# VectorE scales a pair's probabilities before it splits the next pair's queries and keys

### What does this kernel compute?

```python
scores = scale * np.matmul(q, k.transpose(0, 1, 3, 2)) + bias      # 2 x 8 heads, 768 x 768, D = 64
scores = np.where(keep, scores, -1000000000.0)
a = np.exp(scores - np.max(scores, axis=-1, keepdims=True))
a = a / (np.sum(a, axis=-1, keepdims=True) + 1e-09)
x = np.matmul(a, v)                                                # then 1536 x 512
h = x @ w_in; r = np.maximum(h, 0.0); x = (s * (r * r) + b) @ w_out      # d_ff = 2048
h = x @ w_in2; r = np.maximum(h, 0.0); x = (r * r) @ w_out2
```

### Which lines change?

Two calls on VectorE change places in each step that has a pair of heads. `scale_probs` (wait for ScalarE's sums, reciprocal, two scalings) now stands ahead of `split_next` (the cast of the next pair's queries and keys, and the remainder of the queries). No instruction is added or removed; only VectorE's queue changes.

```diff
@@ -1516,10 +1516,10 @@
                     gate_of_last()
                 if pending:
                     split_tile_lo(tile - 1, ps_b)
+                if new:
+                    scale_probs(n, j, ps_s)
                 if new and not is_last_pair(u, g, j):
                     split_next(tile, j)
-                if new:
-                    scale_probs(n, j, ps_s)
                 if is_first(g) and j == (0 if attention else 1) and u:
                     for k in range(KC):
                         split_y_lo(u, k)
```

### What did one profiled run look like?

How to read it: one execution, slowest core, us unless ns; L and a number is a source line. 1 busy time by engine, 2 the same in 40 slices (tenths; PEclk the granted TensorE clock), 3 DMA queues, 4 the chain that set the end, 5 groups by cost and what they waited for, 6 DMA issues and landing times.

```text
span 598.6 us, 11604 instructions
## 1 busy us (share of the span) xinstructions
PE 592.0 (99%) x3485; PEld 509.5 (85%) x3485; DVE 432.5 (72%) x931; ACT 378.4 (63%) x769; POOL 297.1 (50%) x228
## 2 busy tenths in 40 slices
PE   8999999999999999999999999999999999999997
PEld 5788888888888888888888889999898989989896
DVE  6878787878778787755654677667876678866664
ACT  5776666666666666654455468565776656776663
POOL 7247555666655565654555354525343342535341
PEclk9999999999999999999999999999999999999999
DMA  7799733223231311023322300000010000100001
GB/s 191 210 260 261 209 113 103 69 72 91 72 96 54 89 53 37 1 72 109 105 94 83 106 2 2 0 0 1 2 72 0 0 2 1 70 1 2 0 1 70
DMA packets 21137, 41.54 MB, mean 69 GB/s; under 512 B 3041, under 2 KB 11489, under 8 KB 21089
## 3 DMA queue, kind: packets, MB, share of 16 engines
q1 hardware_dynamic: 20368, 40.49, 23.9%
q10 hardware_dynamic: 720, 0.47, 0.3%
HBM read 37.80 MB, written 3.15 MB: 68 GB/s over the span
## 4 chain that ended last, share of the span: by engine, by line
PE 94%; POOL 2%; DVE 1%; issue 1%; DMA 0%; POOLq 0%; ACT 0%; DVEq 0%
PE ps_y L687 15%; PE ps_y L679 14%; PE ps_y L681 14%; PE ps_h L651 7%; PE ps_h L659 7%; PE ps_h L664 7%; PE ps_h L886 4%; PE ps_h L887 4%; PE ps_h L885 4%; PE ps_b L596 3%; PE ps_b L587 2%; PE ps_s L886 2%; PE ps_s L885 2%; PE ps_s L887 2%; PE ps_y L623 1%; PE ps_s L578 1%
## 5 line engine op out<-in xcount | busy, mean ns | idle before, releaser
L679 PE MATMUL ps_y<-g_hi,wout_hi 128*128 128x512 f32 x384 | 150.0, 391 | 0.0
L681 PE MATMUL ps_y<-g_hi,wout_lo 128*128 128x512 f32 x384 | 149.8, 390 | 0.0
L687 PE MATMUL ps_y<-g_lo,wout_hi 128*128 128x512 f32 x384 | 106.4, 397 | 0.0
L1701 POOL TENSOR_TENSOR wout_lo<-w_raw,wout_hi 128x512 fp32r<-128x512 f32 x48 | 64.6, 1345 | 44.8 <-ACT wout_hi L1036 44.8
L1683 POOL TENSOR_TENSOR k_lo<-qk_raw,qk_hi 128x512 fp32r<-128x512 f32 x31 | 46.0, 1483 | 82.1 <-DVE qk_hi L1194 82.1
L679 PEld LDWEIGHTS ps_y<-g_hi,wout_hi 128*128 128x128 f32 x384 | 72.2, 188 | 15.1 <-DVE x_lo L1403 0.5
L681 PEld LDWEIGHTS ps_y<-g_hi,wout_lo 128*128 128x128 f32 x384 | 72.1, 188 | 14.1
L687 PEld LDWEIGHTS ps_y<-g_lo,wout_hi 128*128 128x128 f32 x384 | 69.9, 188 | 12.9
L1695 POOL TENSOR_TENSOR win_parts<-w_raw,win_parts 128x512 fp32r<-128x512 f32 x48 | 69.8, 1454 | 15.1 <-ACT win_parts L929 12.0
L1480 DVE TENSOR_SCALAR g_hi<-square,gate 128x512 fp32r<-128x512 f32 x48 | 50.8, 1059 | 35.8 <-ACT square L1062 34.9
L1116 ACT ACTIVATE relu<-h_sums 128x512 f32<-128x512 f32 x48 | 30.4, 633 | 58.1 <-DVE h_sums L1564 56.0
(11 more groups left out here) (187 smaller groups left out, 1454.6 us busy)
## 6 DMA issues: line engine op xcount, KB each, us to landing
w_raw<-w_in SPq DMA_DIRECT2D x32, 512.0 KB, 4.3
qk_raw<-qk_in SPq DMA_DIRECT2D x62, 192.0 KB, 3.3
values<-v_in SPq DMA_DIRECT2D x40, 132.0 KB, 2.5
out<-staged SPq DMA_DIRECT2D x11, 256.0 KB, 2.1
qk_raw<-lead_in SPq DMA_DIRECT2D x5, 192.0 KB, 3.0
w_raw<-lead_in SPq DMA_DIRECT2D x4, 192.0 KB, 3.6
qk_raw<-lead_in SPq DMA_DIRECT2D x4, 128.0 KB, 2.8
w_raw<-lead_in SPq DMA_DIRECT2D x4, 128.0 KB, 2.8
```

The source lines that it names most:

```text
L679: nc.tensor.matmul(ps_y[:, k, 0:n], wout_hi[:, j % 2, k * P:(k + 1) * P], g, start=bank_read is not None, stop=False)
L681: nc.tensor.matmul(ps_y[:, k, 0:n], wout_lo[:, j % 2, k * P:(k + 1) * P], g, start=False, stop=False)
L687: nc.tensor.matmul(ps_y[:, k, 0:n], wout_hi[:, j % 2, k * P:(k + 1) * P], g_lo[:, j % 2, 0:n], start=False, stop=stop).then_inc(down_done, 1)
L1701: nc.gpsimd.tensor_tensor(wout_lo[:, j % 2], raw[:, CT:], wout_hi[:, j % 2], ALU.subtract).then_inc(wout_lo_done, 1)
```

### How long did it take before?

| | |
|---|---|
| time, median of 3 runs | 600.47 us (600.33 to 600.49) |
| the profiled execution: its own time / its span | 600.44 / 598.6 us |
| busy PE / PEld / DVE / ACT / POOL | 592.0 / 509.5 / 432.5 / 378.4 / 297.1 us |
| granted TensorE clock | 9 tenths or more in all 40 slices |
| chain that ended last | PE 94%, POOL 2%, DVE 1%, issue 1% |
| TensorE's waits from 75 to 360 us | PE ps_b L587 <- DVE work L1239: 0.2 us in all |
| k_lo on GpSimd, L1683 | x31, from 32.7 to 243.2 us; 1271 / 1452 / 1539 ns (least, median, most) |
| gating g_hi on VectorE, L1480 | x48, 50.8 us, mean 1059 ns |

### What did the forecast say?

TensorE was taken as full in the 31 attention steps, so only slack could be lost: 0.1 plus 0.5 us once in each of 8 tiles, 4.8 us. Predicted 605.0 us, slower by 0.75%, range 601.5 to 610.5.

### Faster or slower?

Change in run time: +1.1%.

| | before | after |
|---|---|---|
| time, median | 600.44 us | 606.82 us |
| ratio, 95% interval | | 1.0106 (1.0095 to 1.0118) |
| span of the profiled execution | 598.6 us | 605.0 us |
| busy PE / DVE / ACT / POOL | 592.0 / 432.5 / 378.4 / 297.1 us | 598.6 / 445.9 / 379.5 / 297.6 us |

A forecast was written before the change was run, and what follows sets the result against it.

The forecast's parts named there:

- Nothing can be won by scaling earlier: In the 31 attention steps TensorE is full, waiting 0.2 us in all; transposes needing scaled probabilities already start on time.
- The cast comes 1.4 us later: 1.1 for reciprocal and scaling, 0.3 of new waiting for ScalarE's sums: VectorE waits for the sums until 215.25, then scales; its cast moves from 214.99 to about 216.4.
- VectorE's gating, now under GpSimd's key remainder, may become slower and push that way: Slower VectorE gating could push the loss towards 9 us, the size if every step paid 0.3.
- The scores are 0.1 us late, the second weight remainder 0.5 late, once in a tile: 0.6 us for each of 8 tiles: TensorE stalls on late GpSimd remainders, about once a tile since one stall gives the next deadline room; 4.8 us in all.
- The way to no loss: GpSimd's three instructions get some 0.15 us shorter each, slack just holds, time stays 600.5 us; chance within 0.2%: 0.12.

### Why was the prediction right, and which term of it was off?

The kernel went from 600.44 to 606.82 us. The forecast was 605.0 us, slower, with a range of 601.5 to 610.5. (The sum of its terms, 4.8 us on 600.5, gives 605.3.) The direction and the first step of the mechanism, a later cast that makes GpSimd late, were right. That the sum came near has luck in it: the instruction that caused most of the loss was priced at its old duration, and the waits that carried the forecast turned out not to be what sets the time.

**The main cause.** The scaling now stands ahead of the cast of the next pair's queries and keys, so the cast is late, and with it GpSimd's three remainders: of the keys (`k_lo`) and of the two feed-forward weights (`wout_lo`, `win_lo`). The last of them now lies over VectorE's `g_f`, the float32 copy of the gated block, which takes 1.16 us instead of 0.54 and ends 0.28 us after it. That closes a round of VectorE and GpSimd alone: end of `win_lo`, end of `g_f`, `g_lo`, reciprocal, scaling, cast (2.62 us), then `k_lo`, `wout_lo`, `win_lo` without a pause (4.12 us). It takes 6.74 us, where TensorE has 6.39 us of work to a step. TensorE follows: the scores wait for `k_lo`, and the distance from one pair's scores to the next is 6.76 us. Putting the cast alone back ahead of the scaling brought the time to 599.56 us. Holding back GpSimd's key remainder alone, with VectorE's order untouched, cost 14 us. Cutting `wout_lo` from 512 to 8 columns, so that nothing lies over `g_f`, brought the changed kernel to 601.72 us. Making `win_lo` ahead of `wout_lo`, the same three GpSimd instructions in another order, left it at 606.71 us.

**"Nothing can be won by scaling earlier."** Nearly right, not quite. With the cast in its old place and the scaling earlier, the kernel is 0.96 us faster than before, ratio 0.9984 (0.9974 to 0.9994). It comes from two steps in which the transposes did wait for the scaled probabilities before the change: 0.69 us ahead of the weight load at 44.50 us and 0.62 us ahead of the one at 155.59. Without these waits the first scores start 0.49 us sooner, and the step from 149.99 us takes 6.39 us instead of 6.80. The forecast rested on waits of 0.2 us, read from the matmuls' records from 75 us on; the first step lies ahead of that, and the second wait shows at its full length only on the weight loads.

**"The cast comes 1.4 us later: 1.1 for reciprocal and scaling, 0.3 of new waiting for ScalarE's sums."** The total measures 1.59 us, and its second part is another one. The step that failed here is that all ahead of the scaling would keep its duration. `g_f` went from 0.54 to about 1.15 us in three of four steps, since the later GpSimd queue now has `win_lo` over it. In those 0.61 us the sums come in, so that nothing is waited for. With `wout_lo` 8 columns wide the wait for the sums appears about as forecast (VectorE idle for 0.21 us, the reciprocal 0.29 us later behind `g_lo`), the cast is 1.29 us late, the distance is 6.46 us, and the kernel takes 601.72 us. The same shortening in the kernel before gives 600.55 us, no gain. So the shorter GpSimd queue gives back 5.1 of the 6.4 us. It takes away both the stretching of `g_f` and the lateness of `win_lo`. A run in which only `win_lo` was on time and `g_f` still stretched took 606.71 us, so the stretching suffices for the whole loss; what the late `win_lo` would cost without it was not measured. The other 1.3 us are what the new order still costs in that run, 0.36 of them in the first step, where `wout_lo` stayed wide.

**"VectorE's gating, now under GpSimd's key remainder, may become slower and push that way."** The right worry about the wrong instruction. The gating that runs beside the key remainder, `g_hi`, went from 1.56 to 1.40 us in a typical step. It was under a GpSimd instruction before as well (`wout_lo`), and isn't in the round.

**"The scores are 0.1 us late, the second weight remainder 0.5 late, once in a tile: 0.6 us for each of 8 tiles."** The size for a tile of four steps was near, 0.77 us measured, but by luck, as the division was wrong. The waits for the weight remainder `win_lo` are 5.9 us in the trace, 17 times 0.35 us, and look like the cause. With `win_lo` made ahead of `wout_lo` they are gone, and the kernel still takes 606.71 us: the scores wait 10.9 us in all instead of 7.3, and the distance stays at 6.75. The forecast also took it that one stall gives room to the next deadline, so that a tile pays once. The distances are 6.57, 6.75, 6.76 and 8.36 us instead of 6.39, 6.40, 6.39 and 8.49. In a round that is too long three steps of four pay (0.18, 0.35 and 0.37 us), and only the longer step with the product with the values gives some back (0.13 us).

**The way to no loss** (GpSimd's three instructions shorter by 0.15 us each) did not come: `k_lo` stayed at 1.44 us, `wout_lo` went from 1.29 to 1.47 and `win_lo` from 1.48 to 1.29, so their sum stayed.

### What carries over to other kernels?

When an instruction is moved back in a queue, follow the whole round that starts from the next engine's output and returns to it, and set its length against the work of the engine that is full. Slack of one deadline is not enough: see also which instructions of a neighbouring engine will now lie over which of this one, and price those at their stretched duration. An instruction that can't end before another engine's has ended is a dependency like a semaphore, and can close a round that no wait in the program shows. The wait with the largest total in a waits view may only be where lateness is paid; to find the cause, take that wait away and see whether the time follows.

### What did the runs show of the hardware?

VectorE's `g_f` (a scalar multiply-add of 128x512, float32, in SBUF) takes 0.54 us by itself. Under a GpSimd subtraction it ended 0.28 us after GpSimd's end: begun at 218.60, GpSimd's end at 219.48, its own at 219.76; in the run with the key remainder held back, begun at 224.84, GpSimd's end at 225.70, its own at 225.98. `g_hi` before the change did the same: begun at 217.12, GpSimd's end at 218.40, its own at 218.68. The end hangs on GpSimd's end and not on how long the two overlapped (0.88, 0.86 and 1.28 us): that looks like standing still until the other is done, not like a shared rate. The Trainium skill has this in SBUF — State Buffer, Who interferes with whom: VectorE in a 2-port mode, which `tensor_scalar` can enter, and GpSimd exclude each other: who begins first has the port for the whole instruction, and the other stands still rather than sharing. The traces agree with that.

It goes the other way too. The GpSimd instruction that starts before `g_hi` has ended is the longer one: before the change `win_lo` (start 218.36, end of `g_hi` 218.68) with 1.48 us, and `wout_lo` 1.29; after it `wout_lo` (start 223.50, end of `g_hi` 223.82) with 1.47, and `win_lo` 1.29.

A subtraction on VectorE counts as well. In the steps shown, `k_lo` on GpSimd takes 1.44 us where VectorE's subtraction of the queries' remainder begins just ahead of it, and 1.30 us where only the scaling, which reads PSUM, runs beside it; there the queries' remainder, begun under `k_lo`, takes 0.73 us instead of 0.42. The Trainium skill, SBUF — State Buffer, Who interferes with whom, says that a VectorE instruction with two SBUF inputs contends with a GpSimd instruction that reads SBUF, and that issue order decides who waits; both pairs of numbers agree with it in direction.
